# Moving the scaling of the top-k threshold from VectorE to ScalarE

### Which function is being tuned?

```python
def _attn_ref(q, k, v):                     # q, k, v: 4 x 8 x 576 x 64
    scores = scale * np.matmul(q, k.transpose(0, 1, 3, 2))
    kth = np.partition(scores, -top_k, axis=-1)[..., -top_k:-top_k + 1]   # top_k = 32
    scores = np.where(scores >= kth, scores, -1000000000.0)
    attn = np.exp(scores - np.max(scores, axis=-1, keepdims=True))
    attn = attn / (np.sum(attn, axis=-1, keepdims=True) + 1e-09)
    return np.matmul(attn, v)

def _moe_ref(x, w_in, w_out):               # x: 2304 x 512, d_ff 2048
    h = x @ w_in
    g = np.where(h > 0.0, h, np.exp(np.minimum(h, 0.0)) - 1.0)
    return g @ w_out

def _moe2_ref(x, expert_emb, tau, w1, w2):  # 8 experts of 512 x 1024
    logits = (normalised x) @ (normalised expert_emb).T / tau
    expert_idx = np.argmax(logits, axis=1); gate_w = softmax(logits) at expert_idx
    for e in range(E):
        out[mask] = gate_w[mask] * (np.maximum(x[mask] @ w1[e], 0.0) @ w2[e])
```

### Which lines change?

The product of the threshold with 2^100 becomes an activation on ScalarE. It stands behind the bias's activation and ahead of the ReLU that reads it, with a semaphore of its own, for which the ReLU waits. VectorE's maximum of the threshold now counts up `thr_done` itself, in place of the chain's semaphore, and VectorE's product is gone from between the sum's addition and the reciprocal.

```diff
--- before.py
+++ after.py
@@ -177,7 +177,7 @@
         summed_up, larger_done, folded, ranked = sem("summed_up"), sem("larger_done"), sem("folded"), sem("ranked")
         thr_done, dropped, mask_done, exp_done, rec_done = (
             sem("thr_done"), sem("dropped"), sem("mask_done"), sem("exp_done"), sem("rec_done"))
-        negated = sem("negated")
+        negated, thr_scaled = sem("negated"), sem("thr_scaled")
         tr_done, pt_evac, pv_done = sem("tr_done"), sem("pt_evac"), sem("pv_done")
         weighted, xh_done, xl_done = sem("weighted"), sem("xh_done"), sem("xl_done")
         mlp_done = [sem("mlp_done0"), sem("mlp_done1")]
@@ -952,9 +952,14 @@
                     act.copy(scores[:, T % NSC, hf * HS:(hf + 1) * HS], sc[n % 2][:, 0:HS]).then_inc(sc_evac, 1)
 
 
+            def scaled(T):
+
+                wait(act, thr_done, T + 1)
+                act.activation(thr[:, T % 2, 1:2], thr[:, T % 2, 0:1], ACT.Copy, scale=BIG).then_inc(thr_scaled, 1)
+
             def drop(T):
 
-                wait(act, thr_done, T + 1)
+                wait(act, thr_scaled, T + 1)
                 wait(act, tr_done, T - 2)
                 act.activation(probs[:, T % 3, 0:S], scores[:, T % NSC, :], ACT.Relu,
                                bias=thr[:, T % 2, 1:2], scale=-BIG).then_inc(dropped, 1)
@@ -1067,6 +1072,8 @@
                     prep(u + 1, t // 2)
                 if 0 <= s - 1 < NT:
                     bias(s - 1)
+                if 0 <= s - 2 < NT:
+                    scaled(s - 2)
                 if 0 <= s - 5 < NT and ends_group(s - 5):
                     x_high(group_of(s - 5))
                 if 0 <= s - 2 < NT:
@@ -1240,12 +1247,7 @@
             def threshold(T):
                 chain.until(("meet", T))
                 wait(dve, dropped, T - 1)
-                chain.mark(dve.tensor_reduce(thr[:, T % 2, 0:1], top[:, T % 2, 49:66], AX_X, ALU.max),
-                           ("threshold", T))
-
-            def scaled(T):
-                chain.until(("threshold", T))
-                dve.tensor_scalar(thr[:, T % 2, 1:2], thr[:, T % 2, 0:1], BIG, None, ALU.mult).then_inc(thr_done, 1)
+                dve.tensor_reduce(thr[:, T % 2, 0:1], top[:, T % 2, 49:66], AX_X, ALU.max).then_inc(thr_done, 1)
 
             def total(T):
                 sum_ = rowsum[:, T % 4:T % 4 + 1]
@@ -1310,8 +1312,6 @@
                     eight(new, 1, 1)
                 if summed is not None:
                     total(summed)
-                if old is not None:
-                    scaled(old)
                 if summed is not None:
                     reciprocal(summed)
                 if weighed is not None:
```

### What does the profiler show before the change?

How to read it: one execution, slowest core, us unless ns; L and a number is a source line. 1 busy time by engine, 2 the same in 40 slices (tenths; PEclk the granted TensorE clock), 3 DMA queues, 4 the chain that set the end, 5 groups by cost and what they waited for, 6 DMA issues and landing times.

```text
span 1178.8 us, 24895 instructions
## 1 busy us (share of the span) xinstructions
PE 1105.8 (94%) x7703; PEld 873.2 (74%) x7703; DVE 924.5 (78%) x3453; ACT 739.0 (63%) x1817; POOL 603.5 (51%) x704
## 2 busy tenths in 40 slices
PE   5567899999999999999999999999999999999997
PEld 2344777777688778768877876888977788888886
DVE  6999999999999888999988899993168655536341
ACT  5667886787678567767856876873453444535331
POOL 5798887766766665776666567662000111111211
PEclk9877999999999999999999999999999999999999
DMA  7302011200002110000211000000071365326301
GB/s 244 88 9 64 8 26 26 51 25 7 7 16 54 26 45 16 7 8 16 62 24 40 16 7 7 23 9 1 18 286 32 135 230 193 135 84 229 138 29 42
DMA packets 84009, 73.06 MB, mean 62 GB/s; under 512 B 60518, under 2 KB 64614, under 8 KB 83888
## 3 DMA queue, kind: packets, MB, share of 16 engines
q1 hardware_dynamic: 77712, 56.11, 15.3%
q0 software_dynamic: 3520, 10.75, 2.7%
q10 hardware_dynamic: 2656, 4.74, 1.1%
HBM read 62.14 MB, written 10.22 MB: 61 GB/s over the span
## 4 chain that ended last, share of the span: by engine, by line
PE 81%; DVE 9%; issue 4%; ACT 3%; SPq 1%; DMA 0%; POOL 0%; ACTq 0%; DVEq 0%; POOLq 0%
PE mlp L713 21%; PE mlp L704 17%; PE pv_ps L681 6%; PE sc L652 6%; PE tp L661 4%; PE tp L849 4%; DVE top L1221 3%; PE tp L850 3%; PE tp L853 3%; PE sc L822 3%; PE sc L831 3%; PE sc L823 3%; DVE larger_of L1230 3%; PE prep_ps L625 2%; PE mlp L806 2%
## 5 line engine op out<-in xcount | busy, mean ns | idle before, releaser
L538 POOL TENSOR_TENSOR probs<-scores,probs 128x576 f32<-128x576 f32 x144 | 204.0, 1416 | 205.7 <-ACT probs L959 205.6
L713 PE MATMUL mlp<-g,wout 128*128 128x320 f32 (+1 forms) x1024 | 275.7, 412 | 0.0
L1221 DVE MAX8 top<-larger_of 128x8 f32<-128x288 f32 x576 | 247.0, 449 | 4.5 <-ACT negmax L966 2.0
L713 PEld LDWEIGHTS mlp<-g,wout 128*128 128x128 f32 x1024 | 185.8, 190 | 61.6 <-issue 19.5
L1230 DVE MATCH_REPLACE8 larger_of<-top,larger_of 128x288 f32<-128x288 f32 x432 | 189.2, 443 | 0.0
L704 PE MATMUL mlp<-x_h,win_h 128*128 128x256 f32 (+1 forms) x512 | 165.0, 322 | 12.0 <-ACT mlp L1032 10.1
L704 PE MATMUL mlp<-x_h,win_l 128*128 128x256 f32 (+1 forms) x512 | 152.6, 298 | 0.0
L704 PE MATMUL mlp<-x_l,win_h 128*128 128x256 f32 (+1 forms) x512 | 152.4, 298 | 0.0
L952 ACT COPY scores<-sc 128x288 f32<-128x288 f32 x288 | 102.9, 403 | 55.3 <-PE sc L652 47.6
L1221 DVE MAX8 top<-smaller_of 128x8 f32<-128x288 f32 x288 | 131.7, 457 | 0.0
L982 ACT COPY probs_t<-tp 128x640 f32<-128x640 f32 x144 | 98.8, 686 | 48.2 <-PE tp L662 46.7
(11 more groups left out here) (226 smaller groups left out, 2135.0 us busy)
## 6 DMA issues: line engine op xcount, KB each, us to landing
w_exp<-in_moe_w SPq DMA_DIRECT2D x16, 2048.0 KB, 13.2
raw_q<-in_q SPq DMA_DIRECT2D x64, 64.0 KB, 2.1
raw_k<-in_k SPq DMA_DIRECT2D x32, 128.0 KB, 2.3
vals<-in_v SPq DMA_DIRECT2D x32, 128.0 KB, 2.4
g<-in_moe_w_in SPq DMA_DIRECT2D x8, 512.0 KB, 5.0
wout<-in_moe_w_out SPq DMA_DIRECT2D x1, 4096.0 KB, 17.1
x_rows<-g ACTq DMA_DIRECT2D x12, 256.0 KB, 2.0
x_rows<-g ACTq DMA_DIRECT2D x8, 192.0 KB, 2.1
```

The source lines that it names most:

```text
L538: pool.tensor_tensor(pr, scores[:, T % NSC, :], pr, ALU.subtract).then_inc(mask_done, 1)
L713: mm = pe.matmul(mlp_ps[bank_][:, 0:NB[blk]], wout[:, c, i * P:(i + 1) * P], g[:, c * NB[blk]:(c + 1) * NB[blk]], start=(c == 0), stop=(c ...
L1221: ins = dve.max(ranks(T, half, 8 * r, 8 * r + 8), folds(T, half))
```

### How fast was the old version?

| what | value |
|---|---|
| time, median of 3 runs | 1181.87 us (1181.48 to 1182.28) |
| time of the profiled execution | 1180.56 us |
| its span | 1178.8 us |
| TensorE matmul busy | 1105.8 us (94%) |
| VectorE busy | 924.5 us (78%) |
| ScalarE busy | 739.0 us (63%) |
| GpSimd busy | 603.5 us (51%) |
| mask on GpSimd (L538), 144 times | 204.0 us busy, 205.7 us idle before it, 205.6 of it for the ReLU of L959 |
| ReLU on ScalarE (L959), 144 times | 112.2 us busy, 0.0 us idle before it |

### What did the forecast say?

The prediction took VectorE as the fuller engine from 100 to 300 us and TensorE as setting the pace from 300 to 500 us. It summed 1181.9 - 0.5 + 2.2 = 1183.6 us and forecast 1183.4 us, range 1179.5 to 1187.5.

### Did it help?

About level: a run takes 0.36% more time than it did.

| what | before | after |
|---|---|---|
| median of 7 runs each | 1181.48 us (1180.61 to 1184.98) | 1185.77 us (1181.88 to 1188.76) |
| ratio after to before | | 1.0036, 95% interval 1.0022 to 1.0049 |
| profiled execution | 1180.56 us, span 1178.8 us | 1185.5 us, span 1183.7 us |

What follows compares the result with a forecast made beforehand.

Steps and rivals of the forecast that it cites:

- VectorE gets next to nothing back: Between the sum's addition and the reciprocal on VectorE: dropping the 0.14 us product frees only 0 to 0.05 us per tile.
- ScalarE's chain grows by 0.24 us for each tile: On ScalarE between bias and ReLU: the ReLU and later copies move back about 0.24 us per tile, 35 us in all.
- Where it shows: At TensorE's 9 waits for a bank that ScalarE frees: 0.24 us each, 2.2 us, perhaps 3 with the transposes.
- VectorE's stage gains 0.5 us: In some 30 tiles up to 190 us, where VectorE leads: a gain of likely 0.5 us, at most 1.5.
- ScalarE's free quarter: On ScalarE: about a quarter of its time is free, so most of the added delay is absorbed.
- The total: Whole kernel: 1183.4 us, with chances 0.17 faster by over 0.2%, 0.45 within 0.2%, 0.38 slower by over 0.2%.

### Why the kernel became slower by 0.36%, and what the prediction had right and wrong

The cause is ScalarE's serial product. It stands in front of the ReLU, everything that ScalarE does later in the slot moves back, and both engines that lead the kernel wait for ScalarE's copies. A chain twice as long cost 8.7 us (ratio 1.0074), the chain as changed 4.3 us (1.0036), and a spare activation of the same size for whose result nothing waits 2.1 us (1.0018, with an interval from 0.8 to 3.3 us). With VectorE's product put back beside ScalarE's, the ratio stayed at 1.0036, so what VectorE lost has no measurable part in it.

The intervals of neighbouring points touch, but the traces decide. Each kernel falls behind the kernel before in steps, most of them at the same tiles and again in each batch of 36 tiles. Away from dips of the clock most steps have the size by which the ReLU was moved back in a slot of one of two kinds: with nothing else between the bias and the ReLU, or with the copy of x_h, the first part of the MLP's input, between them. Which slot a step comes from was not traced, and a few have another size (0.12 and 0.33 us in the kernel after). Here are the steps of VectorE's threshold maximum (its start against the kernel before, less the same at the tile ahead of it), all in us:

| kernel | ReLU later, no x_h | steps at tiles 45, 67, 139 | ReLU later, x_h between | steps at tiles 65, 137 |
|---|---|---|---|---|
| spare activation, nothing waits | 0.09 | 0.09, 0.09, 0.09 | 0.09 | 0.09, 0.09 |
| product ahead of the bias | 0.14 | 0.15, 0.15, 0.15 | 0.09 | 0.09, 0.09 |
| the change | 0.23 | 0.24, 0.24, 0.24 | 0.09 | 0.09, 0.10 |
| the change, VectorE's product put back | 0.23 | 0.23, 0.24, 0.24 | 0.09 | 0.09, 0.09 |
| chain doubled | 0.46 | 0.45, 0.47, 0.47 | 0.34 | 0.33, 0.33 |
| chain doubled, tiles 0 to 31 alone | none | 0.00, 0.00, 0.00 | none | 0.00, 0.00 |

The ReLU's delay is a median, counted from the start of the first small activation of the slot. The granted clock is 1.00 in the three slots before tiles 65, 67, 137 and 139 in every one of these runs. So the chain ahead of the ReLU is passed on in full at some tiles of each batch and absorbed at the others: between tiles 28 and 143 the profiled run of the change lost 2.5 us by steps, beside 1.2 us at a dip of the clock, out of about 17 us by which its ReLUs had moved back (0.15 us at each of 115 tiles).

**VectorE gets next to nothing back: right.** The prediction read this from the two starts 0.05 us apart and the reciprocal that follows the addition's end by 0.04 us. After the change the addition and the reciprocal still start 0.17 us apart (medians of the traces). Its slots with no wait take 5.27 and 4.49 us in turn in both kernels, and in the one with the product put back. The product had lain in a gap that the dependence makes anyway. The Trainium skill, "VectorE: DVE Perf Modes", section "The DRAIN you can't avoid", says that a read after a write on the same engine needs a semaphore or another operation between, unless strict ordering is switched on; no run here leaves the wait out. The 0.17 us are what it takes behind an addition of 0.13 us. Only in the first three slots, which add no sum, did the missing product show, with 0.13 us in all.

**ScalarE's chain grows by 0.24 us for each tile: right in 66 of 143 slots, too much in the others.** Where nothing stood between the bias and the ReLU, the distance went from 0.10 to 0.33 us (medians). In the 77 slots where the copy of x_h stands between them, it went from 0.25 to 0.34 us, since that copy covers the wait for the product's end: with the spare activation, for which nothing waits, it is 0.34 us there too. So the mean was 0.15 us, about 22 us over the kernel and not 35 us. The Trainium skill, "ScalarE: Activation LUTs", section "What ACT_TABLE_LOAD costs", gives 186 ns and 0.83 ns for each element for an activation with immediate scale and bias, and an overlap of some 93 ns between neighbours. The trace agrees: the product's median is 193 ns, and such neighbours start 0.10 to 0.11 us apart. The dependence on the product is what takes the overlap away from the ReLU: behind the spare activation it starts 0.20 us after the bias, behind the product 0.33 us.

**Where it shows: only in part.** The prediction put the loss on nine waits of TensorE for a bank that ScalarE frees, at 0.24 us each, 2.2 us. Those waits went from 10.1 to 10.8 us, 0.7 us in all. They do follow the chain: 11.6 us with the chain doubled, and 10.1 us again where only the first 32 tiles had it. The term was about three times too large. Missing beside it was the product with v, which waits for ScalarE's copy of the transposed tile. Between 100 and 880 us TensorE's waits before it grew from 1.3 to 4.4 us, but most of that lies ahead of 200 us, where VectorE leads. From 200 to 880 us there were none before, 0.7 us (three of 0.2 us) after, and 2.4 us with the chain doubled for the tiles from 32 on. The profile names no releaser for these; that they wait for the copy is read from the times. At one place in the kernel before, the copy (L982) ends at 251.23 and TensorE goes from the last transpose into the product with little between:

```profile
250.55 0.68 ACT L982 COPY probs_t<-tp 128x640 f32<-128x640 f32 x1
...
251.17 0.27 PE L625 MATMUL prep_ps<-ident,raw_k 128*128 128x128 f32 x1
...
251.37 1.31 PE L681 MATMUL pv_ps<-probs_t,vals 128*64 128x128 f32 x20
```

In the kernel after:

```profile
252.52 0.68 ACT L987 COPY probs_t<-tp 128x640 f32<-128x640 f32 x1
...
252.90 0.27 PE L625 MATMUL prep_ps<-ident,raw_k 128*128 128x128 f32 x1
...
253.30 1.31 PE L681 MATMUL pv_ps<-probs_t,vals 128*64 128x128 f32 x20
```

Here the product with v starts 0.40 us behind the transpose instead of 0.20 us, and 0.10 us behind the copy's end. This step comes back in each batch of 36 tiles. All the steps between tiles 28 and 114 add up to 1.5 us in the two profiled runs.

**VectorE's stage gains 0.5 us: wrong in sign.** The prediction gave the first stretch, where VectorE leads, a small gain and no loss, because it took ScalarE's free quarter for slack. That quarter is an average. VectorE takes the second half of a tile's scores from PSUM only when ScalarE has copied the half before it, and between 44 and 140 us it had no such wait before and 0.7 us after. One case in the kernel after, with the bias, the product, x_h, the ReLU, the copy of the transposed tile, then the copy of the scores, and VectorE behind it:

```profile
87.37 0.22 ACT L971 ACTIVATE negmax<-top 128x1 f32<-128x1 f32 x1
...
87.48 0.20 ACT L958 ACTIVATE thr<-thr 128x1 f32<-128x1 f32 x1
...
87.72 0.79 ACT L964 ACTIVATE probs<-scores,thr 128x576 f32<-128x576 f32 x1
...
88.39 0.70 ACT L987 COPY probs_t<-tp 128x640 f32<-128x640 f32 x1
...
88.97 0.73 ACT L952 COPY scores<-sc 128x288 f32<-128x288 f32 x2
89.42 0.45 DVE L1224 TENSOR_TENSOR larger_of<-scores,sc 128x288 f32<-128x288 f32 x1 [0.16 <-ACT scores L952]
```

With the doubled chain on the first 32 tiles alone the kernel lost 2.7 us and these waits were 2.3 us; with it on the other 112 tiles it lost 4.4 us and they were gone. Per tile the stage that VectorE leads is the dearer one. The single chain cost less here than half of that: between tiles 4 and 28 its profiled run lost 0.9 us, where the doubled chain lost 3.1 to 3.3 us. Scaling the doubled chain's share (2.7 of 7.1 us) to the 4.3 us would give 1.6 us, which is too much by the trace.

**The total** was forecast as 1183.4 us, 1.5 us over the median of the kernel before as it was known then (1181.87) and 1.9 us over the one measured beside the change (1181.48). It was measured as 1185.77 us, inside the range of 1179.5 to 1187.5, which was wide enough for a gain of 2 us and a loss of 6. The direction held, and so did the mechanism where TensorE leads; where VectorE leads the prediction had none. The size was less than half of the measured 4.3 us, because the early stage came in with the wrong sign and the waits before the product with v were not counted. Of the chances the largest, 0.45, stood on a change within 0.2%, and 0.38 on slower by over 0.2%, which is what came.

**What stays open.** The profiled pair differs by 4.9 us, of which about 1.2 us came with the longer dip of the clock near tile 116, and 0.6 us with the later load of k ahead of tile 4. Neither was tried by itself. The dip is in the run before too, at the same tiles, shorter; with VectorE's product put back beside ScalarE's it is as long as after, and the step at tile 116 is the same (1.13 and 1.16 us). With the doubled chain on the late tiles it is missing (granted clock 1.00 from 644 to 660 us), but that run has another one at 240 us where the kernel before has none, and loses some 1.5 us more there than a chain of that length costs at the same place of the next batches. From 240 to 244 us, that kernel and then the kernel before:

```profile
240.00:244.00 4.00, 4.00 (x37) 3.06 (x37) 2.10 (x7) 1.87 (x5) 0.93 (x2) 0.74 0.00 0
```

```profile
240.00:244.00 4.00, 4.00 (x45) 3.38 (x41) 3.56 (x16) 3.56 (x11) 1.16 (x3) 1.00 0.00 0
```

So a dip is worth 1.0 to 1.5 us in a profiled run, and the runs have some of them at different places. The steps in the table above are there without any. Whether a later ReLU also makes dips longer or more frequent, and so adds to the medians, is not settled: only one execution of each kernel was profiled. The runs of the kernel after scatter over 6.9 us, which leaves room for it.

### What carries over to other kernels?

Before moving a small operation off a full engine, look at the starts on both sides of it. If the next one waits for something else anyway (here the reciprocal for the addition, 0.17 us with or without the product between them), moving it frees nothing. On the engine that takes it over, count the distance between its neighbours' starts and not its own duration: an independent one cost 0.10 us, one that the next must wait for 0.23 us, and less where a third operation can stand between the two. And an engine that is busy three quarters of the time is no reserve when its copies release the leading engines within each slot: a mean of 0.15 us for each of 143 tiles cost 4.3 us. When the times of such runs lie within each other's intervals, compare the starts of one operation tile by tile: the steps at fixed tiles were 0.09, 0.24 and 0.47 us for the spare activation, the chain and the doubled chain, and agreed to 0.02 us where no dip of the clock lay near.

### What did the runs show that I had not expected?

TensorE's clock hardly matters where VectorE leads. From 40 to 80 us the mean granted clock was 0.64 in the kernel with the doubled chain on the early tiles alone and 0.79 in the one with it on all tiles, which run the same instructions there:

```profile
40.00:80.00 40.00, 28.34 (x195) 18.05 (x194) 38.16 (x153) 28.85 (x84) 34.18 (x37) 0.64 0.10 23
```

```profile
40.00:80.00 40.00, 27.09 (x194) 17.57 (x194) 38.33 (x155) 29.20 (x85) 34.41 (x37) 0.79 0.10 23
```

The tiles 4 to 28 took 124.4 and 124.2 us in the two. TensorE was busy for 71% and 68% of that window (28.34 and 27.09 of 40 us), so it could lose some of its clock with little loss to VectorE. Where TensorE leads, a dip of a few microseconds cost 1.0 to 1.5 us.
